# The first group's scores run ahead of the second group's convolution

### What is the reference?

```python
def reference(x, weight, moe, moe2):
    # x (4, 3584, 192), weight (8 heads, 7 taps): causal convolution along the sequence
    w = softmax(weight); out[b, s, h, :] = sum_k w[h, k] * x_pad[b, s + k, h, :]
    x = out.reshape(14336, 192)
    # layer 1: tokens with x @ w_skip > 0 go to one of 8 experts
    logits = x @ w_gate; e = argmax(logits); gate = softmax(logits)[e]
    x = x + gate * (relu(x @ w1[e]) @ w2[e])        # others keep x
    # layer 2: every token goes to the expert with the nearest embedding
    logits = normalize(x) @ normalize(expert_emb).T / tau
    e = argmax(logits); gate = softmax(logits)[e]
    return gate * (relu(x @ w1[e]) @ w2[e])
...
```

### What does the change do?

For group 0 the transpositions and scores are taken out of the loop and run right behind group 0's convolution, without convolutions between them. Group 1's eight convolutions follow in one piece, with the counting of group 0's places behind the sixth. VectorE makes group 0's marks and places in one go, ahead of group 1's copies; ScalarE takes group 0's copies in one go and then group 1's evacuations with group 0's exponentials. The loop runs over groups 1 to 7 as before.

```diff
+        FIRST_PLACES = 5
...
-            for g in range(NG):
+            for k in range(STEPS):
+                copy(0, k)
+            evacuate(1, 0)
+            exponentials(0)
+            for m in range(1, HH):
+                evacuate(1, m)
+            for g in range(1, NG):
                 for k in range(STEPS):
                     if g + 1 < NG and k % 2 == 1:
                         evacuate(g + 1, k // 2)
                     copy(g, k)
-                    if k == 2 and g > 0:
+                    if k == 2 and g > 1:
                         exponentials(g - 1)
...
-            for g in range(NG):
+            for k in range(STEPS):
+                copy(0, k)
+            route = Chain(dve, a_rt)
+            mark_scores(0, route)
+            mark_codes(0, route)
+            mark_buckets(0, route)
+            place(0)
+            for g in range(1, NG):
                 for k in range(STEPS + 1):
                     if k < STEPS:
                         copy(g, k)
-                    if k == 0 and g > 0:
+                    if k == 0 and g > 1:
                         route = Chain(dve, a_rt, (g - 1) * ROUTE)
                         mark_scores(g - 1, route)
...
-            for g in range(NG):
+            for k in range(H):
+                if k < STEPS:
+                    transposes(0, k)
+                if k == 2:
+                    pe.wait_ge(c_rw, 7)
+                    pe.wait_ge(c_zero, ZEROS)
+                if k >= 2:
+                    scores(0, k - 2)
+            scores(0, STEPS - 1)
+            for h in range(H):
+                convolve(1, h)
+                if h == FIRST_PLACES:
+                    positions(0)
+            for g in range(1, NG):
                 for k in range(H):
                     if g + 1 < NG:
                         convolve(g + 1, k)
                     if k < STEPS:
                         transposes(g, k)
-                    if k == 4 and g > 0:
+                    if k == 4 and g > 1:
                         positions(g - 1)
-                    if g == 0 and k == 2:
-                        pe.wait_ge(c_rw, 7)
-                        pe.wait_ge(c_zero, ZEROS)
                     if k >= 2:
                         scores(g, k - 2)
                 scores(g, STEPS - 1)
```

More of the change, by code:

```diff
@@ L1684, in _ @@
                         copy(g, k)
-                    if k == 0 and g > 0:
+                    if k == 0 and g > 1:
                         route = Chain(dve, a_rt, (g - 1) * ROUTE)
                         mark_scores(g - 1, route)
-                    if k == 1 and g > 0:
+                    if k == 1 and g > 1:
                         mark_codes(g - 1, route)
-                    if k == 2 and g > 0:
+                    if k == 2 and g > 1:
                         mark_buckets(g - 1, route)
-                    if k == 4 and g > 0:
+                    if k == 4 and g > 1:
                         if g - 1 == NG - 1 - TAIL:
```

### Where does the old version spend its time?

One profiled execution on the slowest core, in us unless ns is written; L12 is line 12 of the kernel. 1 busy time (PEld: TensorE's weight loads), 2 busy tenths in 40 slices (PEclk: granted clock), 3 DMA queues, 4 the chain that ended last, 5 costly groups with the idle time before them and its releaser, 6 DMA issues.

```text
span 1151.6 us, 28235 instructions
## 1 busy us (share of the span) xinstructions
PE 1095.3 (95%) x8172; PEld 1052.9 (91%) x8173; DVE 764.4 (66%) x2242; ACT 559.4 (49%) x1524; POOL 467.4 (41%) x592
## 2 busy tenths in 40 slices
PE   5999969899999999999889999999999999999996
PEld 3878759799999999998889999999999999999996
DVE  6566768777777777777575656656566565565553
ACT  2444524334352534343355656656565565565553
POOL 1077777212121212121234544445445454454443
PEclk9999959999999999999899999999999999999998
DMA  5455355413313223133033131314113113111111
GB/s 168 137 179 169 109 169 174 128 36 93 100 31 100 68 64 96 30 105 92 24 100 114 53 106 47 113 49 112 49 42 113 49 43 113 49 47 49 49 49 39
DMA packets 63797, 99.43 MB, mean 86 GB/s; under 512 B 10147, under 2 KB 49786, under 8 KB 63632
## 3 DMA queue, kind: packets, MB, share of 16 engines
q1 hardware_dynamic: 42000, 48.28, 15.0%
q0 software_dynamic: 21760, 50.69, 14.8%
HBM read 64.47 MB, written 34.97 MB: 86 GB/s over the span
## 4 chain that ended last, share of the span: by engine, by line
PE 76%; DVE 12%; issue 6%; DMA 2%; DVEq 1%; POOL 1%; ACT 1%; SPq 1%; POOLq 0%
PE ph L1118 32%; PE py L1129 21%; PE py L1134 10%; PE ph L1726 2%; PE ph L1727 2%; DVE h_lo L875 1%; DVE xrow L1589 1%; PE pt L1107 1%; DVE w1s L443 1%; DVE y_sum L935 1%; DMA xg<-bucket_rows 1%; POOL bucket_rows L1495 1%; PE py L1757 1%; PE py L1756 1%; PE pu L1147 1%
## 5 line engine op out<-in xcount | busy, mean ns | idle before, releaser
L1129 PE MATMUL py<-w2s,h_hi 128*128 128x384 f32 x1472 | 440.8, 363 | 0.5 <-DVE h_lo L875 0.5
L1118 PE MATMUL ph<-xa_hi,w1s 128*128 128x256 f32 x1472 | 388.5, 285 | 6.5 <-issue 4.4
L631 ACT ACTIVATE h_hi<-ph 128x512 fp32r<-128x512 f32 x368 | 218.2, 593 | 313.1 <-PE ph L1118 311.7
L1134 PE MATMUL py<-w2s,h_lo 128*128 128x192 f32 x1472 | 346.2, 256 | 1.9 <-DVE h_lo L875 1.7
L875 DVE SCALAR_TENSOR_TENSOR h_lo<-ph,h_hi 128x512 fp32r<-128x512 f32 x368 | 249.2, 689 | 124.5 <-ACT h_hi L631 111.4
L1118 PE MATMUL ph<-xb,w1s 128*128 128x256 f32 x1472 | 294.9, 281 | 0.0
L1118 PEld LDWEIGHTS ph<-xa_hi,w1s 128*128 128x128 f32 x1472 | 279.7, 190 | 7.8 <-issue 5.7
L1134 PEld LDWEIGHTS py<-w2s,h_lo 128*128 128x128 f32 x1472 | 278.7, 191 | 2.3 <-issue 2.3
L1129 PEld LDWEIGHTS py<-w2s,h_hi 128*128 128x128 f32 x1472 | 270.8, 189 | 1.9 <-issue 1.0
L1118 PEld LDWEIGHTS ph<-xb,w1s 128*128 128x128 f32 x1472 | 227.4, 190 | 0.0
L1118 PE MATMUL ph<-xa_lo,w1s 128*128 128x256 f32 x736 | 207.2, 281 | 0.0
(11 more groups left out here) (264 smaller groups left out, 1539.0 us busy)
## 6 DMA issues: line engine op xcount, KB each, us to landing
xg<-bucket_rows POOLq DMA_DIRECT2D x89, 202.0 KB, 2.8
w2raw<-in_moe_w SPq DMA_DIRECT2D x16, 768.0 KB
w1raw<-in_moe_w SPq DMA_DIRECT2D x16, 512.0 KB
w1raw<-in_moe_w SPq DMA_DIRECT2D x32, 256.0 KB
work<-in_x SPq DMA_DIRECT2D x4, 1440.0 KB, 8.1
work<-in_x SPq DMA_DIRECT2D x4, 1344.0 KB, 8.1
bucket_rows<-fill SPq DMA_DIRECT2D x24, 202.0 KB, 3.4
xg_rest<-bucket_rows POOLq DMA_DIRECT2D x58, 64.0 KB, 2.7
```

What stands on the lines that cost most here:

```text
L631: act.activation(h_hi[:, 2 * q:2 * q + 2, :], ph[q][:, :].rearrange("p (c t) -> p c t", c=2), ACT.Relu).then_inc(layers[l]["h_high"], 1)
L1118: ins = pe.matmul(to, w, v[:, :], start=n == 0, stop=n == len(parts) - 1)
L1129: return pe.matmul(py[s][:, 0:2 * D], h_hi[:, f, t], w2s[:, slot, f, :, :].rearrange("p c d -> p (c d)"), start=f == 0, stop=f == FC - 1)
L1134: return pe.matmul(py[s][:, 0:D], h_lo[:, f, t], w2s[:, slot, f, 0, :], start=False, stop=False)
```

### What were the times without the change?

| | |
|---|---|
| time, median of 3 runs | 1157.08 us (1155.46 to 1160.78) |
| the profiled execution | 1153.14 us, span 1151.6 us |
| busy shares of the span | TensorE 95%, VectorE 66%, ScalarE 49%, GpSimd 41% |
| TensorE busy, 40 to 60 us | 19.84 of 20 us, granted clock 1.00 |
| TensorE busy, 140 to 160 us | 14.13 of 20 us, granted clock 0.67 |
| TensorE busy, 160 to 200 us | 35.77 of 40 us, granted clock 0.78 |
| row scatters on GpSimd (L1495) | 112, 112.8 us busy, 83.2 us idle before them |

### What was predicted before the run?

GpSimd's row scatters were taken to set the end, with TensorE nearly level; group 1's places 2.7 us later, against 2.2 us of slack, moved the end by +1 us. Forecast: no change, 1158 us, between 1153.5 and 1163.

### Did it help?

New time over old: 1.0038, so close to no change.

The changed kernel takes 1161.40 us (median of 20 runs; the kernel before, in as many, 1157.09 us). The ratio is 1.0038, with a 95% interval of 1.0024 to 1.0052: slower by 0.4%, or 4.3 us. One of the 20 runs of the changed kernel took 2099.14 us; it is left out of the ratio, and the others lie between 1156.23 and 1165.65 us, with a median of 1161.05. The profiled execution took 1164.26 us, its span is 1162.7 us.

What follows compares the result with a forecast made beforehand.

Steps and rivals of the forecast that it cites:

- the sum: Group 1's places at 74.0 us, its scatters at 74.5 instead of 73.5, GpSimd then full as before: end +1 us.
- group 0's lead: On GpSimd, group 0's scatters start from 45 us, ten us ahead, then wait for group 1; the lead becomes idle time.
- slack in front of group 1: On GpSimd, group 1's places ready at 71.31 us, its scatters begin at 73.54: 2.2 us of slack, then full as before.
- TensorE's lost filling work: On TensorE, 10 us bare, eight convolutions 9 us, counting 0.3: group 2's first convolution near 44 us instead of 40.99.
- the clock in the bare stretch: TensorE's clock falls in the bare stretch's gaps, every later group 6 us later, 1164 us; chance of slower 0.10.

Runs made afterwards that it cites:

- the kernel before with the holes alone: Kernel before, with TensorE's first two convolutions of group 1 held back behind the first copies: 1158.27 us, ratio 1.0028 (1.0007 to 1.0048).

### Why was the prediction right, and where its size came from?

**Verdict: right, with its sum too small.** Forecast was no change beyond 0.5%, at 1158 us between 1153.5 and 1163; measured were 1161.40 us, slower by 0.38% (0.24 to 0.52). The direction of the sum, +1 us, was right; the size was 4.3 us. The main cause is TensorE's clock: in the changed kernel, where TensorE runs group 0's transpositions and scores by themselves and waits twice for the copies, it is granted at 0.50 from 29.7 to 43.4 us, so that group 2's first convolution starts at 49.93 instead of 40.99 us, group 1's scatters at 80.42 instead of 73.54 us, and the first expert tile at 177.18 instead of 169.54 us. With TensorE's two holes of 0.64 and 1.28 us filled by idle transpositions, nothing else altered, the kernel took 1157.86 us, 1.0010 of before (0.9994 to 1.0026), and the first tile came 4.6 us earlier than in the changed kernel. That the time still lies in the range is luck in part: the fall of the clock that the forecast held unlikely came, the first tile was 7.6 us late, and a later stretch that the sum does not have gave some of it back.

**That group 0's lead earns nothing: right, and shown.** The step was that group 0's early scatters would wait for group 1's places, which come behind TensorE's whole next round. In the changed kernel the lead was 4.3 us instead of the ten forecast, and GpSimd sits 11.8 us in front of group 1. With two of group 1's convolutions put back in front, group 0's scatters started 11.5 us earlier than before, group 1's only 0.3 us earlier, and the time was 0.9998 of before (0.9977 to 1.0019).

**That GpSimd has slack in front of group 1 and is full from there on: right, with the slack read too large.** The 2.2 us forecast run from the end of VectorE's place chain, 71.31 us, to the scatter at 73.54. But a scatter that waits for its places starts 0.79 us behind them: at 80.42 us for places at 79.63 in the changed kernel, at 76.43 for 75.64 with the holes filled, at 73.25 for 72.46 with two convolutions put back. So the slack is 1.4 us. The runs bear it out: places 8.3 us late gave scatters 6.9 us late, places 4.3 us late 2.9 us. In the kernel before with the first two convolutions held back, group 1's places were 2.2 us late, which is 0.7 us beyond the slack; its scatters began 2.2 us late all the same, because group 0's own, which they follow, had begun 2.2 us late. From group 1's start on GpSimd ran through in the changed kernel, and the sixth group's last scatter came 6.8 us late.

**The term that was mis-sized: TensorE's lost filling work, put at 3 us and measured at 8.9.** It was worked out at full clock: scores to 35 us, then the eight convolutions and the counting in 9.3 us. The scores ended near 38 us and the convolutions took 12.1 us, since both ran at half clock for part of the way. With the holes filled the scores ended at 35.3 us, near the forecast; the same term was 5.0 us, with 3.4 us of the stretch still at half clock, and group 1's places came at 75.64 us, 4.3 us late instead of the 2.7 forecast.

**The rival that was named, and given too little weight: the clock in the bare stretch.** The forecast said that the clock might fall in the gaps of the bare stretch, by the granted clock of 0.67 around 150 us, and move every later group by 6 us, to 1164 us. That is what happened: group 2's first convolution came 6 us later than the sum at full clock had it, and group 1's scatters 6.9 us later than before. The median of 1161.40 us is below the rival's 1164 for the part that is given back later. In these traces the trigger is the pair: two holes and then transpositions and small products without convolutions; the clock fell 2.6 us behind the second hole. So it did in all four traces in which TensorE's work has this order and the holes are open. With the holes but convolutions among the rest, the clock stayed at 1.00 in two traces; with a bare rest of 8 us but the two holes closed by real convolutions, it stayed at 1.00 in the one trace; with the holes closed by idle transpositions 3.4 us of half clock were left, behind a wait of 0.45 us at the end of the scores. Whether it matters when exactly the holes come was not tried. The Trainium skill, on the page "TensorE: Matmul & The Clock Gate", in the section "A second HAM failure mode: psum-queue depth-cycling", tells of a kernel whose clock goes back and forth between its two levels because TensorE idles for moments between groups of products that cycle through PSUM banks. This trace agrees in part: two banks taken in turn, no idle time above 1.28 us, and a clock of 0.50; but here the clock fell once, and it stayed down while TensorE was busy.

**Why 7.6 us at the first tile are 4.3 us at the end: shown in part.** In two of three traces the kernel before takes 3.8 us longer from its first tile (169.4 and 169.1 us) to a weight split on VectorE (261.6 and 261.0 us) than in the trace that the prediction rested on (169.5 to 257.75 us). There TensorE waits for fetched tiles, and the clock falls (granted, in the windows of 5 us from 215 and 220 us, 0.68 and 0.64 in one, 0.82 and 0.50 in the other, and 1.00 twice in the first trace). The changed kernel takes 88 to 89 us for that stretch in all three of its traces, as the first trace of before does. The trace read for the prediction was thus not the typical one behind 215 us: its execution took 1153.14 us where the median is 1157. What makes the fall milder behind a later first tile is open, and so is what the stages behind 261 us add.

**Not at fault: the marks and places in one go.** With TensorE's order changed and group 0's marks, counting and places left in the loop, the kernel took 1160.46 us, 1.0040 of before (1.0016 to 1.0064), and the clock fell as in the changed kernel: the loss is in the order of TensorE's work.

**Left open.** No trace shows an execution of the changed kernel below 1160 us, or one near 1165 us of the kernel before with the holes alone; the latter's median, 1158.27 us or 1.0028 of before (1.0007 to 1.0048), is thus not explained to its end.

### What carries over to other kernels?

Before moving a stage ahead, look for the next thing that its consumer waits for: a lead of 11.5 us on the first group was worth nothing, because the second group's places came no earlier. Where interleaved work is taken apart, price the bare half at both clocks: here TensorE's holes of 1.9 us moved the first tile by 2.4 us by themselves, and by 7.6 us with the short products behind them. If a stage is to run ahead, leave enough of the long products in its gaps; two of eight convolutions put back kept the clock at 1.00 in the one trace taken.

A slack is read from where the consumer would start, not from where its input is ready: of the 2.2 us between places and scatter 0.8 went into the hand-over.

### What did the runs show of the hardware?

The granted clock fell to 0.50 at 29.7 us, 2.6 us behind the second of two holes of 0.64 and 1.28 us, while TensorE was busy 1.94 of 2 us again, and it stayed there for 13.6 us although TensorE was busy throughout; it rose while the convolutions ran. Nearly the same holes (0.64 and 1.24 us) with convolutions behind them left it at 1.00 in two traces, and so did waits of 1.17 and 1.18 us between group 0's convolutions in the kernel before: the products behind those, at 17.98 and 21.61 us, go on at the pace of full clock, 0.53 to 0.67 us each. A later fall, around 222 us, stood in two of three traces of the same kernel, so a single trace does not show what the clock costs typically.

The column of the granted clock is not to be trusted at the start. It says 1.00 for the first 20 us of the kernel before, but the first products there advance by 1.26 and 1.04 us, the pace of half clock:

```profile
10.78 1.46 PE L1726 MATMUL ph<-work,xrow 128*128 128x336 f32 x2 [10.78 <-DVE xrow L1589]
12.04 1.25 PE L1727 MATMUL ph<-work,xrow 128*128 128x312 f32 x2
13.08 0.98 PE L1726 MATMUL ph<-work,xrow 128*128 128x336 f32 x2
```
